# Matmul operand rows 504 elements apart in SBUF instead of 502

**Trace summary.** The page is one execution under the profiler, slowest core; times in us unless marked ns, Lnnn a source line. Parts: engine busy times, 40 slices in busy tenths (PEclk is TensorE's granted clock), DMA queues, the critical chain, the costliest instruction groups (busy, mean ns, idle before and its releaser), DMA issues.

```text
span 1933.9 us, 21334 instructions
## 1 busy us (share of the span) xinstructions
PE 1919.9 (99%) x8452; PEld 1589.3 (82%) x8452; DVE 1431.7 (74%) x1665; ACT 1260.3 (65%) x1320; POOL 0.2 (0%) x4
## 2 busy tenths in 40 slices
PE   7999999999999999999999999999999999999999
PEld 6888888888888888888888888888888888888887
DVE  8978767876876877777787687677677777777665
ACT  6867656765765765676675576576566667567555
POOL 0000000000000000000000000000000000000000
PEclk9999999999999999999999999999999999999999
DMA  7642112013112211100111311200000000000000
GB/s 280 244 146 81 52 59 84 29 36 129 56 41 91 74 52 67 54 6 22 33 39 36 110 55 52 91 31 6 11 22 6 11 22 6 1 22 1 1 11 22
DMA packets 37955, 105.82 MB, mean 55 GB/s; under 512 B 4312, under 2 KB 14808, under 8 KB 37600
## 3 DMA queue, kind: packets, MB, share of 16 engines
q1 hardware_dynamic: 35840, 90.53, 13.7%
q10 hardware_dynamic: 2016, 13.94, 2.1%
HBM read 85.91 MB, written 27.82 MB: 59 GB/s over the span
## 4 chain that ended last, share of the span: by engine, by line
PE 98%; DMA 1%; DVE 1%; ACT 0%; SPq 0%; issue 0%
PE ps L964 98%; DMA x<-x 1%; DMA ab<-scratch_a 0%; DMA scratch_a<-est 0%; PE ps L1115 0%; DVE kbuf L917 0%; DVE u L922 0%; SPq L361 0%; DVE pq L747 0%; PE ps L987 0%; DVE u L923 0%; DVE wsp L724 0%; DVE gh L882 0%; ACT u L690 0%; ACT gh L696 0%
## 5 line engine op out<-in xcount | busy, mean ns | idle before, releaser
L964 PE MATMUL ps<-gh,wo 128*128 128x502 f32 x4596 | 1119.0, 392 | 0.1
L964 PEld LDWEIGHTS ps<-gh,wo 128*128 128x128 f32 x4596 | 868.3, 189 | 188.5 <-DVE gh L882 1.0
L964 PE MATMUL ps<-y,wi 128*128 128x502 f32 x2304 | 555.0, 390 | 0.0
L964 PEld LDWEIGHTS ps<-y,wi 128*128 128x128 f32 x2304 | 434.2, 189 | 88.2
L929 DVE TENSOR_TENSOR u<-kbuf,ps 128x1004 f32<-128x1004 int32 x192 | 230.4, 1200 | 345.3 <-ACT kbuf L705 345.2
L882 DVE TENSOR_TENSOR gh<-u,gh 128x1004 fp32r<-128x1004 f32 x384 | 459.9, 1198 | 4.2 <-ACT u L697 2.1
L705 ACT ACTIVATE kbuf<-ps 128x1004 int32<-128x1004 f32 x192 | 193.7, 1009 | 348.3 <-PE ps L964 347.2
L690 ACT ACTIVATE u<-u 128x1004 f32<-128x1004 f32 x192 | 200.8, 1046 | 164.7 <-DVE u L923 164.5
L964 PE MATMUL ps<-eo,weo 128*128 128x502 f32 x1146 | 291.0, 389 | 0.0
L964 PEld LDWEIGHTS ps<-eo,weo 128*128 128x128 f32 x1146 | 215.6, 188 | 45.1 <-issue 0.2
L717 ACT ACTIVATE u<-u 128x1004 f32<-128x1004 f32 x192 | 200.4, 1044 | 65.2 <-DVE u L929 65.2
(11 more groups left out here) (93 smaller groups left out, 331.2 us busy)
## 6 DMA issues: line engine op xcount, KB each, us to landing
ring<-scratch_t SPq DMA_DIRECT2D x72, 378.0 KB, 4.0
xin<-x SPq DMA_DIRECT2D x36, 512.0 KB, 3.3
out<-osb SPq DMA_DIRECT2D x23, 502.0 KB, 3.6
scratch_t<-tables ACTq DMA_DIRECT2D x12, 756.0 KB, 4.6
raw<-scratch_eo SPq DMA_DIRECT2D x11, 502.0 KB, 5.0
scratch_eo<-est SPq DMA_DIRECT2D x14, 376.5 KB
stage_t<-tables SPq DMA_DIRECT2D x6, 756.0 KB, 16.1
tab_odd<-scratch_t ACTq DMA_DIRECT2D x2, 2268.0 KB, 11.5
```

What stands on the lines that cost most here:

```text
L964: op = pe.matmul(out_, a, b, start=start and i == 0, stop=stop and i == len(todo) - 1)
```

**Old kernel.**

- time, median of 3 runs: 1936.03 us (1935.9 to 1936.29)
- the profiled execution's own time: 1935.89 us
- its span: 1933.9 us
- granted TensorE clock, mean: 1.00 of full speed (2.4 GHz)
- PE busy: 1919.9 us (99%), 8452 matmuls
- PEld busy: 1589.3 us (82%)
- DVE busy: 1431.7 us (74%)
- ACT busy: 1260.3 us (65%)
- share of the chain that ended last: PE 98%, DMA 1%, DVE 1%

**Reference program.**

```python
X = np.fft.fft(x, axis=1)                    # x: (4, 3008, 256)
X = np.fft.fft(X, axis=2)
x = X.real.astype(np.float32).reshape(12032, 256)

h = x @ moe_w_in                             # (256, 2048)
r = np.maximum(h, 0.0)
x = (r * r) @ moe_w_out                      # (2048, 256)

h = x @ moe2_w_in
return (h * np.cos(h)) @ moe2_w_out
```

**Patch.** The tiles `y1`, `gh` and `eo` get rows of 504 elements (2,016 bytes) instead of 502 (2,008 bytes). Every use goes through a view of the first 502, so the instructions are the same and read and write the same number of elements. The areas behind them in the arena move up by 64 to 128 bytes.

```diff
 T = 502
+TS = 504
@@
     A_WO1, A_WI2, A_WO2, A_Y1, A_GH, A_EO, A_KBUF, A_OSB, A_AB, A_F = (
-        32768, 65536, 98304, 131072, 147136, 163200, 171264, 187328, 195392, 197472)
+        32768, 65536, 98304, 131072, 147200, 163328, 171392, 187456, 195520, 197600)
@@
-    y1 = area(A_Y1, A_GH, *pair("y1", [P, 2, 2, T], F32R))
-    gh = area(A_GH, A_EO, *pair("gh", [P, 2, 2, T], F32R))
-    eo = area(A_EO, A_KBUF, *pair("eo", [P, 2, T], F32R))
+    y1 = [y[:, :, :, 0:T] for y in area(A_Y1, A_GH, *pair("y1", [P, 2, 2, TS], F32R))]
+    gh = [g[:, :, :, 0:T] for g in area(A_GH, A_EO, *pair("gh", [P, 2, 2, TS], F32R))]
+    eo = [e[:, :, 0:T] for e in area(A_EO, A_KBUF, *pair("eo", [P, 2, TS], F32R))]
```

**Forecast.** The prediction took the matrix engine to bound the kernel from end to end and expected no gain from moving rows onto the 32-byte grid: 1936.0 + 0 us. It forecast 1935.5 us, between 1924 and 1941 us.

**Outcome.** Run time stayed within half a per cent, down by 0.24%.

| | before | after |
|---|---|---|
| time, median (13 runs each) | 1936.03 us | 1931.29 us (1930.82 to 1932.08) |
| ratio | | 0.9976, 95% interval 0.9967 to 0.9984 |
| the profiled execution's own time, and its span | 1935.89, 1933.9 us | 1930.82, 1928.8 us |
| PE busy | 1919.9 us | 1915.5 us |
| DVE busy, ACT busy | 1431.7, 1260.3 us | 1431.9, 1261.7 us |

What follows compares the result with a forecast made beforehand.

Steps and rivals of the forecast that it cites:

- within 0.2%: The likeliest case for the whole kernel: a time within 0.2% of the kernel before, chance 0.57.
- The matrix engine bounds the kernel from end to end: Matrix engine is 98% of the chain that ended last; 1 ns on each of about 8,060 matmuls is 8 us.
- A start off the 32-byte grid costs nothing: Operand rows: odd `eo` rows, off the grid, looked no slower than even ones; gain expected from moving them 0.
- The writers in two pieces: Vector and scalar instructions filling these tiles now write two rows with a gap, not 1,004 elements; moves nothing.
- the slack of the other two engines: Vector and scalar engines have slack beside the matrix engine, so changes to their writes move nothing.
- The sum: Whole kernel: 1936.0 + 0 us, the change being worth nothing.
- The way to faster: Matmuls' 228 ns hold delay depending on operand places; 1 ns less each gives 1928 us, 2 ns 1920; faster by over 0.2%: 0.28.
- The way to slower: Writes to new addresses meet matmul reads more often, adding 1 ns each: 1944 us; slower by over 0.2%: 0.15.

**Why the prediction's range held and what it missed.**

The measured time, 1931.29 us against 1936.03 (ratio 0.9976, interval 0.9967 to 0.9984), lies in the range given, 1924 to 1941 us. The forecast was 1935.5 us with "within 0.2%" as the likeliest case at 0.57; what came was faster by 0.24%, a case that had 0.28. The range held, because it left room for up to 1.5 ns per matmul on the fast side; the likeliest case, and the argument for it, did not.

The main cause: the longer rows of the tile ahead pushed the tile `gh` 64 bytes up, and its rows then stood at another distance from the weights that the matrix engine loads while it streams them. `gh0` is the high part of the split activations that the down products read, kept in two places by turns, two rows in each. With rows 502 apart and `eo` at its new place, moving `gh` by these 64 bytes took the kernel from 1939.25 to 1926.57 us. Before the change, 261 matmuls, each streaming the first row of a place of `gh0`, took 255 ns to the next start where the mean is 229, 6.8 us in all; after, none takes more than 238. That the distance to the weights does this was shown by moving everything except the two weight tiles `weo` and `wo1` by 64 bytes, with rows 502 apart: all 154 slow matmuls that use `wo1` disappeared, the products with the other weights kept their spacing within 1 ns in 4,254 of 4,467 cases, and the kernel took 1931.24 us. Moving weights and data together by 64 bytes left 1936.16 us and nearly every spacing equal to the nanosecond. The distance is not all of it: with `gh` and its weights at their old places and only `eo` and what lies behind it 128 bytes up, the kernel took 1939.25 us, and 136 of its 256 slow matmuls stood on the first row of the second place, where 36 had been.

Point by point:

- **The matrix engine bounds the kernel from end to end, and 1 ns on each matmul is 8 us.** Right. It was busy 4.4 us less after the change, and the span fell by 5.1 us.
- **A start off the 32-byte grid costs nothing, seen in one product whose aligned row took 0.69 us for three matmuls and the other 0.67 us.** The conclusion held, the reading did not carry it: the steps were counted one matmul early, and the rows took 680 and 682 ns. After the change, with both on the grid, they took 688 and 687 ns. Over all of them the mean spacing on the first and second row of `eo` went from 226.5 and 227.1 to 227.4 and 228.1 ns, so being on the grid did not bring the second nearer to the first. With the rows left 502 apart and only the places moved the kernel took 1926.57 us, 4.7 us less than with the rows put on the grid. With `eo` at its new place, rows of 504 in `gh` saved 9.3 us at the old place of `gh` (1939.25 to 1929.97) and cost 5.2 us at the new one (1926.57 to 1931.73), so the length has no worth of its own.
- **The writers in two pieces, and the slack of the other two engines, move nothing.** Right: with their instructions cut to 32 of 502 columns from the 49th item on, which leaves out most of the MLPs' nonlinear work, the matmuls kept their spacing within 1 ns in 7,835 of 7,851 cases and the kernel took 1936.48 us.
- **The sum: the change is worth 0 us.** This is the step that failed. From "being off the grid costs nothing" it went on to "moving the rows gains nothing". The diff also moves the areas by 64 and 128 bytes, and the argument had no term for that. The measured terms, from the spacings of 7,851 matmuls: 4,359 that read `gh` went from 230.0 to 228.7 ns, 5.8 us less (the 261 of 255 ns alone 6.7 us less, the others together 0.9 us more: the low part of the second row, for one, went from 226.0 to 231.8 ns); 2,220 that read `y1` took 0.16 ns more each, 0.3 us more; 1,056 that read `eo` went from 226.8 to 227.8 ns, 1.0 us more. Together 4.4 of the 4.7 us.
- **The way to faster, "the 228 ns hold some delay that depends on where operands lie, beyond what one pair of rows shows".** That is what happened, at 0.6 ns per matmul where 1 ns was priced at 8 us. The evidence for a higher chance was in the same timeline: of the 20 matmuls from 1003.06 us on, two took 255 ns and the others 221 to 236, all of one shape, which cannot be a fixed cost. One pair of rows of `eo` could not show the 255 ns, since only rows of `gh` had it.
- **The way to slower, writes that meet reads more often.** The run with the short writers speaks against it: at the old places, with most of the writes gone, the spacings stayed.

What no run settles is what the two streams share. The Trainium skill, TensorE: Matmul & The Clock Gate, section "Step-by-step: what each phase is for", gives the matrix engine two independent read ports, one for the moving data and one for the weights. The trace agrees in that loads of 187 to 197 ns overlap the matmuls, but it differs in that one stream's place decides how long the other's matmul takes, 255 ns against 229; whether at the port, in the memory behind it or in the order of issue, the runs do not tell. Section "Back-to-back issue gap" of that page leads, with its formula N / 2.4 + 2.5 for the isolated gap, to an estimate of 212 ns for 502 columns, and gives about 131 ns per matmul at 512 columns for a stream of pairs of load and matmul; here, in such a stream, the matmuls on `gh`, `y1` or `eo` had a mean of 226.8 ns or more in every run. Nor is it known how the spacing depends on the distance: the 255 ns of the down products with `wo1` stayed when these weights moved by 16,384 bytes, and from one output half to the next, 512 bytes on, and they depend on the matmuls before as well.

**What to carry to other kernels.**

When a stream of matmuls with a weight load each bounds a kernel, compare the spacing of matmuls of one shape, one by one, and not only their mean: repeated outliers at one tile point to places, and moving that tile by 32 to 128 bytes against its weights is a change to try that adds no instruction (here 11.8 us of 1936 with the offsets alone; moving the wrong tile, `eo`, cost 3.2 us). A change of padding or of row length always moves what lies behind it; time the shift alone before the padding gets the credit, or the blame. And read a timeline of weight loads with care: a load that runs ahead of its matmul shows the spacing of the matmul before it. Such gains are no rule of alignment and do not add up: each layout has to be timed.

**What the runs showed of the hardware that was not expected.**

- The spacing of matmuls with 32-bit operands depends on the distance in SBUF between the data that is streamed and the weights that are loaded meanwhile. Over eleven layouts, with the same instructions in the same order, the mean spacing of the matmuls of 502 columns ranged from 227.3 to 229.2 ns and single ones from 220 to 255 ns; the kernel took 1924.2 to 1939.25 us.
- It is fixed by the layout and the order of the matmuls and not by the work of the vector and scalar engines: cutting the vector engine's busy time from 1431.7 to 528.6 us and the scalar engine's from 1260.3 to 470.3 us changed no spacing by more than 1 ns but 16 of 7,851.
- A start on a multiple of 32 or 64 bytes, counted from the start of the arena, is neither needed nor enough: the slowest row, the first of `gh0`, stood on both, and the fastest kernel, at 1924.20 us, has rows of 2,008 bytes, of which three in four start off the 32-byte grid in `gh` and `y1`.
- A spacing also carries something over from the matmuls before it: with `eo` and what lies behind it moved by 128 bytes and `gh` and its weights in place, the slow matmuls on `gh` went from 225 and 36 on the first rows of its two places to 120 and 136.
